# Order of ScalarE's work in a Fourier stage, and a row scale taken from sums of squares

### What does this kernel compute?

```python
X = np.fft.fft(np.fft.fft(x, axis=1), axis=2).real      # x: 8 x 3072 x 256, float32
x = X.reshape(24576, 256)
# first expert layer (8 experts, F = 1024)
logits = x @ w_gate;  e = argmax(logits);  g = softmax(logits)[e]
y = g * (relu(x @ w1[e]) @ w2[e])
# second expert layer: routed by cosine to expert_emb, temperature tau
yn = y / (norm(y) + 1e-6);  logits = yn @ en.T / tau
e = argmax(logits);  g = softmax(logits)[e]
out = g * (relu(y @ v1[e]) @ v2[e])
```

### What was edited?

Three things. In the Fourier stage ScalarE evicts two more tile pairs and one transform before it builds late chunk 8, and later it builds chunks 2 and 3 ahead of the scaling of weights, and chunks 4 to 7 behind both. The scales of the weights take five operations instead of seven. In the first expert layer the scale of a row comes from its sum of squares, which ScalarE takes from `y_ps` at the start of a step, and not from its largest magnitude, which VectorE took; VectorE's epilogue now waits for those sums, and the squares of the scaled rows are gone.

```diff
+def scale_of_norm(ch, nc, s, total, top_exp, tmp):
+    field = (380 + 2 * top_exp) << 22
+    ch.step(nc.vector.tensor_scalar(tmp, total, SSTINY, None, ALU.max))
+    ch.step(nc.vector.tensor_scalar(s.bitcast(I32), tmp.bitcast(I32), 1, HALFEXP, ALU.logical_shift_right, ALU.bitwise_and))
+    ch.step(nc.vector.tensor_scalar(tmp.bitcast(I32), s.bitcast(I32), -1.0, float(field), ALU.mult, ALU.add))
+    ch.step(nc.vector.tensor_scalar(s.bitcast(I32), tmp.bitcast(I32), POW2, None, ALU.bitwise_and))
...
# ScalarE, Fourier stage, batch(b)
                 even_n(b, 0)
-                rows_2(8)
                 before(6)
-                rows_2(9)
                 even_n(b, 1)
                 before(8)
+                rows_2(8)
+                rows_2(9)
+                before(10)
                 rows_2(10)
-                before(10)
                 rows_2(11)
                 w_squares(b, 0)
                 even_n(b, 2)
...
                 even_part(b, 0)
-                rows_1(0, 1)
+                rows_1(0, 2)
                 even_n(b, 3)
                 even_part(b, 2)
+                rows_1(2, 4)
                 w_hi(b, 0)
-                rows_1(1, 2)
                 even_part(b, 4)
-                rows_1(2, 6)
                 w_hi(b, 1)
-                rows_1(6, 8)
+                rows_1(4, 8)
...
# VectorE, weight_scales(b)
-                ch.step(v.reciprocal(s_, tmp))
-                ch.step(v.tensor_scalar(tmp.bitcast(I32), s_.bitcast(I32), 1, None, ALU.logical_shift_right))
-                ch.step(v.tensor_scalar(s_.bitcast(I32), tmp.bitcast(I32), HALFEXP, None, ALU.bitwise_and))
+                ch.step(v.tensor_scalar(s_.bitcast(I32), tmp.bitcast(I32), 1, HALFEXP, ALU.logical_shift_right, ALU.bitwise_and))
...
# ScalarE, first expert layer
-                if first_layer:
-                    act.wait_ge(sm["rows_out"], 2 * b + 2)
-                    for r in range(2):
-                        s.activation(sq[:, r], xout[:, par, r, 0:D], ACT.Square, accum_out=sc[:, 5, r:r + 1]).then_inc(sm["sumsq"], 1)
+            def squares(b):
+                act.wait_ge(sm["y_done"], b + 1)
+                if later(b, 1):
+                    act.wait_ge(sm["root"], b)
+                    act.wait_ge(sm["scale"], b)
+                for r in range(2):
+                    s.activation(sq[:, r], y_ps[:, r, 0:D], ACT.Square, accum_out=sc[:, 5, r:r + 1]).then_inc(sm["sumsq"], 1)
...
             def step(b, par, m, up=True, turn=True, ep=True):
+                if ep and first_layer:
+                    squares(b - 2)
                 for i in range(4):
...
# VectorE, first expert layer, epilogue_a(b)
                 dve.wait_ge(sm["y_done"], b + 1)
+                dve.wait_ge(sm["sumsq"], 2 * b + 2)
...
-                ch.step(v.tensor_reduce(sc[:, 0, :], y_ps[:, :, 0:D], AX.X, ALU.max, apply_absolute_value=True))
                 ch.step(v.tensor_reduce(sc[:, 11, :], y_ps[:, :, D:W2C], AX.X, ALU.max))
                 ch.step(v.tensor_tensor(rt[:, 0], y_ps[:, :, D:W2C], sc[:, 11, :].unsqueeze(2).to_broadcast([P, 2, E]), ALU.subtract))
-
-                scale_pow2(ch, nc, sc[:, 3, :], sc[:, 0, :], XMAX, sc[:, 1, :])
+                scale_of_norm(ch, nc, sc[:, 3, :], sc[:, 5, :], XEXP, sc[:, 1, :])
                 v.reciprocal(sc[:, 4, :], sc[:, 3, :]).then_inc(sm["scale"], 1)
...
# epilogue_b(b)
-                ch.step(v.tensor_tensor(sc[:, 14, :], sc[:, 8, :], sc[:, 6, :], ALU.mult))
+                ch.step(v.tensor_tensor(sc[:, 14, :], sc[:, 7, :], sc[:, 6, :], ALU.mult))
```

More of the change, by code:

```diff
@@ L52 @@
 XMAX = 8.0
+XEXP = 7
 W1EXP = 8
@@ L60 @@
 SSTEPS = 6
-WSTEPS = 7
+WSTEPS = 5
 KE = H // 2 + 1
@@ L738, in weight_scales @@
                 ch.step(v.tensor_scalar(tmp, w_tot, SSTINY, None, ALU.max))
-                ch.step(v.reciprocal(s_, tmp))
-                ch.step(v.tensor_scalar(tmp.bitcast(I32), s_.bitcast(I32), 1, None, ALU.logical_shift_right))
-                ch.step(v.tensor_scalar(s_.bitcast(I32), tmp.bitcast(I32), HALFEXP, None, ALU.bitwise_and))
+                ch.step(v.tensor_scalar(s_.bitcast(I32), tmp.bitcast(I32), 1, HALFEXP, ALU.logical_shift_right, ALU.bitwise_and))
                 for q, top in ((0, W1EXP), (1, W2EXP)):
[L743 to L746, removed]
+                    v.tensor_scalar(tmp[:, q:q + 1].bitcast(I32), s_[:, q:q + 1].bitcast(I32), -1.0,
+                                    float((380 + 2 * top) << 22), ALU.mult, ALU.add).then_inc(sm["dvW"], 1)
+                ch.n = 4
+                dve.wait_ge(sm["dvW"], WSTEPS * b + ch.n)
                 ch.step(v.tensor_scalar(s_.bitcast(I32), tmp.bitcast(I32), POW2, None, ALU.bitwise_and))
@@ L1201, in moe_phase @@
         "w_in0", "w_in1", "w_sumsq", "w_all", "w_scale", "w_hi", "w_lo", "w_out", "dvW", "winv")}
-    EP = 23 if first_layer else 1
+    EP = 22 if first_layer else 1
     def at(tensor_slice, idx):
@@ L1542, in epilogue_a @@
                 ch.step(v.tensor_tensor(sc[:, 8, :], sc[:, 7, :], sc[:, 4, :], ALU.mult))
-                assert ch.n == 14, ch.n
+                assert ch.n == 13, ch.n
             def epilogue_b(b):
                 ch = Chain(dve, sm["ep"], EP, b)
-                ch.n = 14
+                ch.n = 13
                 dve.wait_ge(sm["root"], b + 1)
-                ch.step(v.tensor_tensor(sc[:, 14, :], sc[:, 8, :], sc[:, 6, :], ALU.mult))
+                ch.step(v.tensor_tensor(sc[:, 14, :], sc[:, 7, :], sc[:, 6, :], ALU.mult))
                 ch.step(v.tensor_scalar(sc[:, 14, :], sc[:, 14, :], 1e-6, tau_b[:, 0:1], ALU.add, ALU.mult))
@@ L1557, in epilogue_c @@
                 ch = Chain(dve, sm["ep"], EP, b)
-                ch.n = 17
+                ch.n = 16
                 pos = Chain(dve, sm["pos"], 3, b)
```

### What did one profiled run look like?

The page is one execution under the profiler, slowest core; times in us unless marked ns, Lnnn a source line. Parts: engine busy times, 40 slices in busy tenths (PEclk is TensorE's granted clock), DMA queues, the critical chain, the costliest instruction groups (busy, mean ns, idle before and its releaser), DMA issues. The chain is left out here.

```text
span 3021.4 us, 79534 instructions
## 1 busy us (share of the span) xinstructions
PE 2589.2 (86%) x21948; PEld 2221.9 (74%) x21949; DVE 1741.3 (58%) x5634; ACT 1136.3 (38%) x2740; POOL 770.3 (25%) x747
## 2 busy tenths in 40 slices
PE   6665640999999999989899992999999999999997
PEld 3444430888878787878777881888888888888887
DVE  6776752677777777777777782333333333333332
ACT  2344441444444444444444441333333333333332
POOL 0456465122222222222222222111111111111111
PEclk9787765999999999999999995999999999999999
DMA  7657465222222222222222125111111111111110
GB/s 266 250 187 248 150 241 229 72 72 72 74 70 73 69 76 65 72 71 72 70 72 69 58 85 227 50 48 46 47 49 45 49 47 49 46 49 49 49 46 17
DMA packets 100747, 279.06 MB, mean 92 GB/s; under 512 B 18558, under 2 KB 36746, under 8 KB 90769
## 3 DMA queue, kind: packets, MB, share of 16 engines
q1 hardware_dynamic: 69920, 195.53, 19.5%
q0 software_dynamic: 30576, 80.17, 7.3%
HBM read 161.16 MB, written 118.28 MB: 92 GB/s over the span
## 5 line engine op out<-in xcount | busy, mean ns | idle before, releaser
L1311 PE MATMUL m_h_ps<-m_xT,wall 128*128 128x256 f16 x9888 | 1136.3, 276 | 58.6 <-issue 55.3
L1335 PE MATMUL m_y_ps<-wall,m_h 128*128 x9888 | 1135.2, 275 | 31.3 <-ACT m_h L1397 16.0
L1311 PEld LDWEIGHTS m_h_ps<-m_xT,wall 128*128 x9888 | 974.0, 99 | 191.2 <-issue 68.8
L1335 PEld LDWEIGHTS m_y_ps<-wall,m_h 128*128 128x128 f16 x9888 | 960.6, 98 | 173.8 <-issue 43.5
L1397 ACT ACTIVATE m_h<-m_h_ps 128x512 f16<-128x512 f32 x824 | 473.0, 593 | 1325.1 <-PE m_h_ps L1311 1324.7
L1492 DVE SCALAR_TENSOR_TENSOR m_h<-m_h_ps,m_h 128x512 f16<-128x512 f32 x824 | 560.1, 690 | 430.4 <-ACT m_h L1397 413.3
L1663 POOL DMA_INDIRECT out<-m_xout,m_dest x206 | 200.3, 972 | 947.5 <-ACT m_xout L1405 914.1
L1663 POOL DMA_INDIRECT rows<-m_xout,m_dest x206 | 233.9, 1135 | 666.7 <-DVE m_xout L1577 633.4
L480 POOL DMA_INDIRECT rows<-rowbuf,dest x192 | 229.0, 1193 | 245.6 <-issue 133.6
L1405 ACT ACTIVATE m_xout<-m_y_ps,m_sc 128x256 f32<-128x256 f32 x412 | 172.4, 472 | 152.6 <-DVE m_sc L1529 141.5
L1294 PE MATMUL m_t_ps<-ident,m_xin 128*128 128x128 f32 x824 | 128.0, 278 | 118.8 <-DMA m_xin<-rows 118.8
(11 more groups left out here) (210 smaller groups left out, 1746.1 us busy)
## 6 DMA issues: line engine op xcount, KB each, us to landing
m_xin<-rows SPq DMA_DIRECT2D x206, 258.0 KB, 2.6
wall<-in_x_fold SPq DMA_DIRECT2D x16, 1536.0 KB, 7.3
wall<-w_parts SPq DMA_DIRECT2D x24, 1024.0 KB, 14.4
wall<-in_moe_w SPq DMA_DIRECT2D x32, 512.0 KB, 7.4
m_wf<-in_moe_w SPq DMA_DIRECT2D x32, 512.0 KB, 5.7
w_parts<-m_wparts SPq DMA_DIRECT2D x16, 1024.0 KB, 8.3
w_parts<-wall SPq DMA_DIRECT2D x8, 1056.0 KB, 10.7
wall<-w_parts SPq DMA_DIRECT2D x8, 1056.0 KB, 16.7
```

Source lines behind the costliest of these rows:

```text
L1311: last = t.matmul(h_ps[:, f // 2, f % 2, :], w[:, wp, c, f * P:(f + 1) * P], xT[:, par, xp, c, :], start=(n == 0), stop=(n == 3 * KC - 1))
L1335: last = t.matmul(y_ps[:, r, 0:cols], h[:, par, hp, f, r * P:(r + 1) * P], w[:, wp, f, 0:cols], start=(n == 0), stop=(n == 3 * FC - 1))
```

### How fast was the old version?

| | before |
|---|---|
| median of 3 (lowest to highest) | 3022.35 us (3022.26 to 3023.71) |
| profiled execution, its span | 3023.24 us, 3021.4 us |
| mean granted TensorE clock | 0.935 of full |
| TensorE (PE) busy | 2589.2 us (86%) |
| VectorE (DVE) busy | 1741.3 us (58%) |
| ScalarE (ACT) busy | 1136.3 us (38%) |
| GpSimd (POOL) busy | 770.3 us (25%) |

### Faster or slower?

New time over old: 0.9681, so faster.

| | before | after |
|---|---|---|
| median (lowest to highest), 4 executions each | 3022.31 us (3021.85 to 3023.71) | 2924.16 us (2922.65 to 2933.29) |
| ratio to the kernel before, 95% interval | | 0.9681 (0.9660 to 0.9701) |
| profiled execution, its span | 3023.24 us, 3021.4 us | 2933.29 us, 2930.6 us |
| VectorE busy | 1741.3 us | 1669.2 us |

A forecast was written before the change was run, and what follows sets the result against it. The prediction took a loop, not an engine, to bound the Fourier stage and TensorE the first expert layer. It summed 3022 - 51 - 2 = 2969, with 0 net for that layer, and said 2971 us, range 2945 to 3002.

The forecast's parts named there:

- The main cause, the Fourier stage: Fourier stage: moving the eviction, next transform and another pair ahead of late chunk 8's wait saves 6 x 8.5 = 51 us.
- the shorter scale chain: Weight scaling in the Fourier stage: gives at most part of ScalarE's 1.45 us wait, about 2 us in all.
- the slots would come free a few us sooner: Fourier stage: chunks 2 and 3 come ahead of a 2.0 us weight scaling, so their slots free a few us sooner.
- about 46: Fourier stage: expected period between batches in us, from 54.7, since scatters still land late and transfers get denser.
- the 8.5 us a batch of the sum: Fourier stage: saving expected in each of six batches that build late chunks, 51 us together.
- VectorE's floor of 40 us: Fourier stage: VectorE's busy share of a 54.7 us period, 250/340 of it, taken as the least period.
- The failed step: the first expert layer, counted as 0 net: First expert layer: TensorE is the limit; VectorE loses a 0.69 us reduction but waits for two squares; 0 net.
- The way to the other side: Epilogues over 1 us later cost TensorE 0.7 us in 103 blocks, +72; Fourier gives only 20: 3074 us; slower 0.05.

### Why was the prediction right about the Fourier stage and wrong about the total?

The time fell from 3022.3 to 2924.2 us, more than the forecast of 2971 us, whose range began at 2945. One term of the sum was missed whole.

**The main cause, the Fourier stage: right, in mechanism and in size.** The prediction said that VectorE and TensorE stood because ScalarE's next eviction was queued behind late row chunk 8, which waited 10 to 12 us for its slots, and that moving the eviction ahead would save 51 us over six batches, with 2 us more for the shorter scale chain. With the whole Fourier part alone the kernel took 2967.7 us, 54 us less than before, and the first turn of the expert layer came at 476 us and not 530. With nothing but the early eviction it took 2981.0 us, so 41 of the 54 us are that one step; the other 13 are the order of the earlier rows and the scales together, which no run separates. In the traces that part shortened the stretch from chunk 0 to the next late chunk 8 by 1.4 us a batch (25.3 to 23.9), where the prediction said that the slots would come free a few us sooner. The distance between late chunks fell from 54.7 to 44.4 us in the middle of the stage, where I had said about 46. Over five such periods the mean fell from 52.9 to 44.4 us, which is the 8.5 us a batch of the sum. VectorE's floor of 40 us was not reached: the stage still waits for TensorE's products (6.1 us ahead of one eviction) and for slots (1.7 us).

**The failed step: the first expert layer, counted as 0 net.** Its part of the change gave 44 us (2967.7 with the Fourier part alone against 2924.2 with all; 42 us by the ratios to the kernel before). The cause is that VectorE, not TensorE, set the pace in about half of the blocks, and that the change took 0.7 us out of VectorE's step there. The prediction said that the down product had idled 31 us in all, so TensorE was the limit, and that ScalarE's squares would cancel the reduction taken off VectorE. Even the 31 us that it read came back for the most part: the down product's idle time fell to 6 us. Both halves took an average for every block. VectorE was busy 985 of 1296 us in this layer, which looks like room. But its step is an in-order list, and in the steps with weight work there was none. VectorE's timeline in the kernel before, from one chain's head (L1524) to the next:

```profile
908.32 0.69 DVE L1524 TENSOR_REDUCE m_sc<-m_y_ps 128x2 f32<-128x512 f32 x1 [0.60 <-issue]
...
918.68 1.28 DVE L1615 SCALAR_TENSOR_TENSOR m_wparts<-m_wf,m_wmax,m_wparts 128x1024 f16<-128x1024 f32 x1
919.88 0.68 DVE L1524 TENSOR_REDUCE m_sc<-m_y_ps 128x2 f32<-128x512 f32 x1
...
930.45 1.28 DVE L1615 SCALAR_TENSOR_TENSOR m_wparts<-m_wf,m_wmax,m_wparts 128x1024 f16<-128x1024 f32 x1
931.66 0.68 DVE L1524 TENSOR_REDUCE m_sc<-m_y_ps 128x2 f32<-128x512 f32 x1
```

With a weight operation of 1.28 us in it, the distance from head to head is 11.56 and 11.78 us, VectorE does not wait at the second and the third head, and nowhere between the three does it stop for more than 0.15 us. TensorE's block takes 11.2 us where nothing holds it. So VectorE set the pace of these blocks. After the change, the head of the chain is L1541:

```profile
859.52 0.17 DVE L1541 TENSOR_REDUCE m_sc<-m_y_ps 128x2 f32<-128x16 f32 x1
...
869.25 1.28 DVE L1630 SCALAR_TENSOR_TENSOR m_wparts<-m_wf,m_wmax,m_wparts 128x1024 f16<-128x1024 f32 x1
870.56 0.17 DVE L1541 TENSOR_REDUCE m_sc<-m_y_ps 128x2 f32<-128x16 f32 x1
...
881.72 0.17 DVE L1541 TENSOR_REDUCE m_sc<-m_y_ps 128x2 f32<-128x16 f32 x1 [1.79 <-ACT m_sq L1424]
```

The loaded step takes 11.04 us, under TensorE's 11.2, and the next one waits 1.79 us for ScalarE's squares. Where VectorE has room it waits for the squares. Where it has none they are done just in time. Ahead of the head at 870.56 the weight operation ends at 870.53, and the last readout of the squares at 870.52:

```profile
870.32 0.20 ACT L1424 ACTIVATION_READ_ACCUMULATOR m_sq<-m_y_ps 128x1 f32 x1
```

Over the 32 steps behind a weight operation the squares ended up to 0.6 us ahead of VectorE in 28 and up to 0.4 us behind it in four. So a further cut of VectorE's step would soon meet the squares. With a reduction of 0.69 us and an unused result put back ahead of the chain, the kernel took 2962.9 us and lost 38 of the 44 us (by its ratio to the kernel before). Put back behind the count, where neither the row scale nor the count of the same block waits for it, it cost 37 us as well (2969.6 us, again by the ratio). There the trace shows the step at 11.68 us again:

```profile
944.58 0.17 DVE L1541 TENSOR_REDUCE m_sc<-m_y_ps 128x2 f32<-128x16 f32 x1
...
947.20 0.68 DVE L1555 TENSOR_REDUCE m_sc<-zrow 128x2 f32<-128x512 f32 x1
...
955.06 1.28 DVE L1632 SCALAR_TENSOR_TENSOR m_wparts<-m_wf,m_wmax,m_wparts 128x1024 f16<-128x1024 f32 x1
956.26 0.17 DVE L1541 TENSOR_REDUCE m_sc<-m_y_ps 128x2 f32<-128x16 f32 x1
```

The length of VectorE's step in about half of the blocks, not the place of the reduction within it, is what the change cut.

**How VectorE's lateness reached TensorE.** The prediction read TensorE as the limit from the 31 us of idle time ahead of the down product. TensorE takes a block's up product, count product, turn and down product in that order, and the count product waits for VectorE's count. In one block of the kernel before:

```profile
911.37 0.17 DVE L1539 TENSOR_TENSOR m_cnt<-m_rt 128x8 bf16<-128x8 f32 x1
...
911.61 0.10 PEld L1347 LDWEIGHTS m_r_ps<-m_cnt,tri 128*128 128x128 bf16 x1
...
912.83 1.42 PE L1335 MATMUL m_y_ps<-wall,m_h 128*128 x11 [0.40 <-DVE m_h L1492]
```

The weight load of the count product follows the count's end (911.54) within 0.1 us, and the down product begins 1.29 us after it. In the eight traces the down product never began less than 1.1 us after the count where a turn stands between them, and in the kernel before it began 1.1 to 1.3 us after it in the fourth and fifth block of each six. In the last two blocks of the layer, where no turn stands between, the least distance was 0.92 us, so the turn's 0.63 us are not simply added. What the rest is, no run shows. The releaser that the profile names, a DVE eviction, belongs to the next block and holds nothing. Nor is the last block of each six explained, where the down product came 1.5 to 2.5 us after the count in the kernel before. About half of the gain of a full group lies in these last blocks (2.5 of 5.5 us, against 2.4 in the fourth and fifth). That VectorE's longer step causes it is shown: with the reduction put back at the head of the chain these blocks took 12.6 and 13.8 us on average, with the change 11.5 and 12.4. The path there is open. The Trainium skill's page "TensorE: Matmul & The Clock Gate", in "Step-by-step: what each phase is for", says that TensorE keeps matmuls in program order and pulls only weight loads ahead. The trace agrees with the first: in the block above the count product began at 911.72, the turn at 911.79 and the down product at 912.83.

The other hand-off, the rows that have to leave the accumulator, has little more room. In the block above they had left at 911.31, 1.5 us ahead of the down product. With the count computed ahead of the row scale, VectorE's work unchanged, the kernel was 83 us slower than before (3104.9 us), since TensorE then waited 98 us for the rows to leave the accumulator. So an earlier count in exchange for a later row scale is no way to this gain; less work in the step was.

**Beyond idle time.** Of the 38 us that the two traces show for this layer, 29 are idle time of TensorE and 9 busy time. The 9 us are not a better clock: the granted clock over the layer was 0.98 before and 0.97 after, and up and down products together were busy 1156.6 us in both. They come from records of neighbouring products that overlap where TensorE goes straight on and do not where it stops. So idle time alone understates what the stops cost. The clock can matter for a single block: from 860 to 868 us of the kernel before it was 0.79, between the two levels of 1.2 and 2.4 GHz on average. A down product that had stood 1.51 us took 7.25 us there and not 5.58. Outside the layer's last blocks this is the only such down product in either trace.

The Trainium skill's page "Perfetto Trace Analysis", in "Identifying the Most-Contended Engine", takes the engine with the highest occupancy as the one to optimize, and judges TensorE by its share of peak and the busy share of its weight loads, not by that of the matmuls. Over the whole layer before, the weight loads were busy 79% (1028.8 of 1296.5 us) and VectorE 76% (985.4), so by the weight loads TensorE comes first, as in the prediction, but barely. In the loaded step at 908.32 VectorE comes first, with 10.16 us against 9.67 of the weight loads, in a step of 11.56 us:

```profile
908.32:919.88 11.56, 11.16 (x102) 9.67 (x101) 10.16 (x39) 5.80 (x17) 2.52 (x3) 1.00 0.12 41
```

(The columns are PE, PEld, DVE, ACT, POOL, clock, DMA share and GB/s.) By the matmuls' busy time TensorE would lead in both, with 92% and 97%.

**The way to the other side** that the prediction feared, 0.7 us a block from the later chain and a Fourier gain of only 20 us, did not come. In the blocks without weight work the chain did begin later (typically 1.4 us after the start of TensorE's up product, where it had been 0.5), but the distance between turns stayed at the floor of 11.2 us. The Fourier stage gave 54 us.

### What carries over to other kernels?

When an engine waits in order for a resource that comes late, put ahead of that wait everything that other engines need and that is ready; that was worth 41 us here. In a software pipeline (each engine at work on another block at the same time), compare each engine's step with the bottleneck's step kind by kind of step, not by the average: VectorE, busy 76% of the first expert layer, still paced about half of its blocks, and 0.7 us of work a block was worth 38 us. To find such steps, look at consecutive heads of the engine's chain: no wait between them and a distance above the bottleneck's own mean that it sets the pace.

### What did the runs show that I had not expected?

A reduction of 0.69 us whose result nobody used cost 37, 38 and 46 us at three places in the same list of operations. The intervals of the three ratios overlap, so a difference between the places is not shown; that each costs far more than nothing is. Between the row scale and the count it also lengthened blocks without weight work of their own (12.0 us, where the floor is 11.2), which the other two places left at 11.2 to 11.3 us.

The down product's least distance to its two releasers was steady over the kernels: 1.1 us after the count where a turn stands between them, 0.92 us where none does, and 0.15 us after the rows had left the accumulator where those were last. The reason for the first two is open.

Putting the eviction ahead of the wait for slots did not make the slots free any sooner (25.3 against 25.4 us from chunk 0 to the next late chunk 8). It took 7.3 us a batch out of the other stretch of the loop.
